# Bias rows, first loads and W_sg transposes put in another order at the start of an attention kernel

### What is the reference?

```python
def attention(q, k, v, s):
    scores = q @ k.T / sqrt(D)
    cum = cumsum(max(s, 0), axis=-1)
    bias = minimum(-(cum[:, :, :, None] - cum[:, :, None, :]), 0)
    scores = where(causal, -1e9, scores + bias)
    return softmax(scores) @ v

def moe(x, w_in, g_ln, w_sg, b_sg, w_out):
    u, v = split(gelu(x @ w_in))
    v_n = (v - mean) / sqrt(var + 1e-6) * g_ln
    v_s = einsum('ts,bsd->btd', w_sg, v_n) + b_sg
    return x + (u * v_s) @ w_out

def moe2(x, w_gate, w_local, w1, w2):
    # each token goes to one expert e (its own best, or the one of the token before)
    return p[e] * (relu(x @ w1[e]) @ w2[e])
```

### Which lines change?

The bias rows' constant parts are set by GpSimd instead of VectorE, two memsets of W_sg tiles are dropped, and the rows are stored right behind the second pair's loads. q of the first pair is loaded from ScalarE's queue, k from SP's. The third pair's q and k and the second pair's bias rows are loaded ahead of v, w_in and w_out. The memsets for the second set of q and k tiles go from VectorE to GpSimd. Row tiles 0 to 2 of W_sg stay in step 0 (tile 2 now in tbank), tiles 3 and 4 go between the scores of pair 0 in step 1, both through tbank.

```diff
@@ block.sync @@
+        def load_head(eng, m, u, raw, src):
+            eng.dma_start(raw[m % 2][:, 0:FULL, u, :],
+                          src[2 * m + u, 0:FULL * P, :].rearrange("(t p) d -> p t d", p=P)).then_inc(kq_in[m % 2], 16)
+
+        def load_tails(eng, m, rows, src):
+            eng.dma_start(k_raw[m % 2][rows, FULL, :, :],
+                          src[2 * m:2 * m + 2, FULL * P:S, :].rearrange("u p d -> p u d")).then_inc(kq_in[m % 2], 16)
...
             sp.dma_start(s_rows[:, :], sf).then_inc(s_in, 16)
-            load_kq(0)
+            for u in range(2):
+                load_head(sp, 0, u, k_raw, kf)
+            load_tails(sp, 0, TOP, kf)
             sp.dma_start(wsg_raw[:, 0:FULL, :],
                          w_sg[0:FULL * P, :].rearrange("(t p) n -> p t n", p=P)).then_inc(w_sg_landed, 16)
             sp.dma_start(wsg_raw[0:LAST, FULL, :], w_sg[FULL * P:S, :]).then_inc(w_sg_landed, 16)
             load_kq(1)
+            sp.wait_ge(aug_built, 6)
+            sp.dma_start(aug_k_dram, aug[:, 0, :, :]).then_inc(aug_stored, 16)
+            sp.dma_start(aug_q_dram[:, :, BOTH_ALL[0]], aug[:, 1, :, :]).then_inc(aug_stored, 16)
+            sp.dma_start(aug_q_dram[:, :, BOTH_TAIL[1]], aug[:, 1, :, TAIL]).then_inc(aug_stored, 16)
             sp.wait_ge(gate_cleared, 1)
...
-            sp.wait_ge(aug_built, 6)
-            sp.dma_start(aug_k_dram, aug[:, 0, :, :]).then_inc(aug_stored, 16)
...
             sp.wait_ge(aug_stored, 48)
             sp.wait_ge(consts, 2)
             load_aug(0)
             sp.wait_ge(k2_copied, 1)
             load_aug_k(0)
+            sp.wait_ge(k_turned, 1)
+            load_kq(2)
+            sp.wait_ge(consts, SETS)
+            load_aug(1)
             sp.wait_ge(late_sets, 4)
             load_v(0)
             sp.dma_start(win_raw[:, :, :], w_in.rearrange("(k p) n -> p k n", p=P)).then_inc(w_in_landed, 16)
             sp.dma_start(wout_raw[:, :, :], w_out.rearrange("(k p) n -> p k n", p=P)).then_inc(w_out_landed, 16)
-            sp.wait_ge(consts, 3)
-            for m in range(1, PAIRS):
+            sp.wait_ge(k2_copied, 2)
+            load_aug_k(1)
+            load_v(1)
+            for m in range(2, PAIRS):
...
@@ block.gpsimd @@
+            nc.gpsimd.memset(aug[:, 0, 2:4, :], 1.0).then_inc(aug_built, 1)
+            nc.gpsimd.memset(aug[:, 1, 0:2, :], 1.0).then_inc(aug_built, 1)
...
+            for u in range(2):
+                nc.gpsimd.memset(q2[2 + u][:, :].bitcast(F32), 0.0).then_inc(consts, 1)
+                nc.gpsimd.memset(q1[2 + u][:, Q_ZERO[u]].bitcast(F32), 0.0).then_inc(consts, 1)
+            nc.gpsimd.memset(k2[3][TOP, :].bitcast(F32), 0.0).then_inc(consts, 1)
...
             pool.wait_ge(late_sets, 5)
-            pool.wait_ge(consts, 2)
+            pool.wait_ge(consts, SETS)
...
@@ block.scalar @@
+            for u in range(2):
+                load_head(act, 0, u, q_raw, qf)
+            load_tails(act, 0, BOTTOM, qf)
             for g in range(PAIRS + 2):
...
                     exps(0, 0, g - 1)
                     exps(0, 1, g - 1)
+                if g == 1:
+                    high_row(3)
...
                     exps(0, 2, g - 1)
+                    if g == 1:
+                        high_row(4)
...
                 if g == 0:
-                    for j in range(ST):
+                    for j in range(3):
+                        high_row(j)
...
@@ block.vector @@
-            nc.vector.memset(wsg_h[:, FULL, :].bitcast(F32), 0.0)
-            nc.vector.memset(wsg_l[:, FULL, :].bitcast(F32), 0.0)
-            nc.vector.memset(aug[:, 0, 2:4, :], 1.0)
-            nc.vector.memset(aug[:, 1, 0:2, :], 1.0).then_inc(aug_built, 2)
...
                     row_max(0, 0, g - 1)
                     row_max(0, 1, g - 1)
+                if g == 1:
+                    low_row(3)
...
                     low_k(g)
+                if g == 1:
+                    low_row(4)
...
                 if g == 0:
-                    for j in range(ST):
...
-                    for u in range(2):
-                        nc.vector.memset(q2[2 + u][:, :].bitcast(F32), 0.0)
-                        nc.vector.memset(q1[2 + u][:, Q_ZERO[u]].bitcast(F32), 0.0)
-                    nc.vector.memset(k2[3][TOP, :].bitcast(F32), 0.0).then_inc(consts, 1)
+                    for j in range(3):
+                        low_row(j)
...
@@ block.tensor @@
+            def turn_row(j):
+                k = rows_of[j]
+                for i in range(ST):
+                    r = rows_of[i]
+                    mm = turn_part(row_bank(j)[0:k, P * i:P * i + r], wsg_raw[0:r, i, P * j:P * j + k], r)
+                mm.then_inc(wsg_turned, 1)
...
+                    if g == 1:
+                        pe.wait_ge(low_done, 2)
                     scores(0, 0, a)
                     scores(0, 1, a)
+                if g == 1:
+                    pe.wait_ge(low_done, 3)
+                    turn_row(3)
                 if alive(g):
                     turn_tails(g)
...
                     scores(0, 2, a)
                     scores(0, 3, a)
+                if g == 1:
+                    pe.wait_ge(low_done, 4)
+                    turn_row(4)
...
                     if a:
                         pe.wait_ge(recip_tail, a)
+                    else:
+                        pe.wait_ge(low_done, ST)
                     turn_probs(0, 1, a)
...
                 if g == 0:
                     pe.wait_ge(w_sg_landed, 32)
-                    for j in range(ST):
...
-                    pe.wait_ge(low_done, ST)
+                    for j in range(3):
+                        turn_row(j)
```

More of the change, by code:

```diff
@@ L366, in moe_block @@
         SHARES = 16
+        SETS = 7
         FIRST_SHARES = 3
@@ L392, in moe_block, with row_bank @@
         REST_OUT = slice(3 * P, S)
+        def row_bank(j):
+            return (wide_of + [tbank[:, :, :].rearrange("p a n -> p (a n)")])[min(j, 2)]
         def alive(m):
@@ L421, in load_kq @@
             def load_kq(m):
-                b = m % 2
                 for u in range(2):
[L424 to L430, removed]
+                    load_head(sp, m, u, k_raw, kf)
+                    load_head(sp, m, u, q_raw, qf)
+                load_tails(sp, m, TOP, kf)
+                load_tails(sp, m, BOTTOM, qf)
             def load_v(m):
@@ L461, in _ @@
                 sp.dma_start(wgate[:, :, E:E + 1], w_local.rearrange("(k p) e -> p k e", p=P)).then_inc(misc_in, 16)
-            sp.wait_ge(aug_built, 6)
-            sp.dma_start(aug_k_dram, aug[:, 0, :, :]).then_inc(aug_stored, 16)
-            sp.dma_start(aug_q_dram[:, :, BOTH_ALL[0]], aug[:, 1, :, :]).then_inc(aug_stored, 16)
-            sp.dma_start(aug_q_dram[:, :, BOTH_TAIL[1]], aug[:, 1, :, TAIL]).then_inc(aug_stored, 16)
             sp.wait_ge(aug_stored, 48)
@@ L474, in _ @@
             sp.dma_start(wout_raw[:, :, :], w_out.rearrange("(k p) n -> p k n", p=P)).then_inc(w_out_landed, 16)
-            sp.wait_ge(consts, 3)
-            for m in range(1, PAIRS):
-                if m >= 2:
-                    sp.wait_ge(scored[1][3], m - 1)
+            sp.wait_ge(k2_copied, 2)
+            load_aug_k(1)
+            load_v(1)
+            for m in range(2, PAIRS):
+                sp.wait_ge(scored[1][3], m - 1)
                 load_aug(m)
-                if m + 1 < PAIRS and m >= 1:
+                if m + 1 < PAIRS:
                     sp.wait_ge(k_turned, m)
@@ L484, in _ @@
                 load_aug_k(m)
-                if m >= 2:
-                    sp.wait_ge(av_done[0], m - 1)
+                sp.wait_ge(av_done[0], m - 1)
                 load_v(m)
@@ L541, in weights @@
                     nc.gpsimd.tensor_copy(wsg_l[BOTTOM, FULL, :], wsg_l[TOP, FULL, :].bitcast(F32)).then_inc(consts, 1)
-                    pool.wait_ge(consts, 5)
+                    pool.wait_ge(consts, SETS + 2)
                     pool.wait_ge(w_in_landed, 16)
@@ L557, in _ @@
                 if alive(m):
-                    if m == 1:
-                        pool.wait_ge(consts, 3)
                     pool.wait_ge(tails_high, m + 1)
@@ L627, in last_probs_out, with high_row @@
                 nc.scalar.copy(pT4[m % 2][:, :], tbank[:, 1, :]).then_inc(last_left, 1)
+            def high_row(j):
+                act.wait_ge(wsg_turned, j + 1)
+                nc.scalar.copy(wsg_h[0:rows_of[j], j, :], row_bank(j)[0:rows_of[j], 0:S]).then_inc(high_done, 1)
+            for u in range(2):
+                load_head(act, 0, u, q_raw, qf)
+            load_tails(act, 0, BOTTOM, qf)
             for g in range(PAIRS + 2):
@@ L658, in _ @@
                 if g == 0:
-                    for j in range(ST):
-                        act.wait_ge(wsg_turned, j + 1)
-                        nc.scalar.copy(wsg_h[0:rows_of[j], j, :],
-                                       wide_of[j % 2][0:rows_of[j], 0:S]).then_inc(high_done, 1)
+                    for j in range(3):
```

(12 more changed lines are left out.)

### Where does the old version spend its time?

The page is one execution under the profiler, slowest core; times in us unless marked ns, Lnnn a source line. Parts: engine busy times, 40 slices in busy tenths (PEclk is TensorE's granted clock), DMA queues, the critical chain, the costliest instruction groups (busy, mean ns, idle before and its releaser), DMA issues.

```text
span 785.4 us, 15260 instructions
## 1 busy us (share of the span) xinstructions
PE 728.8 (93%) x5003; PEld 637.0 (81%) x5004; DVE 459.5 (59%) x1020; ACT 343.7 (44%) x747; POOL 200.9 (26%) x377
## 2 busy tenths in 40 slices
PE   4599999999979999999999979999999999999892
PEld 3598888888868999989999958788888888887771
DVE  7588999888635626526436466754646556463221
ACT  2377787778635116125043270552515525251110
POOL 4259888765330000000000002112121221212112
PEclk9899999999999999999999997999999999999997
DMA  7732343332000000000005076552616536101010
GB/s 165 224 80 66 80 95 69 84 88 66 17 16 1 1 1 1 1 1 1 2 1 215 25 268 243 189 212 98 240 58 230 195 110 236 60 16 55 19 53 13
DMA packets 80940, 70.57 MB, mean 90 GB/s; under 512 B 61358, under 2 KB 61358, under 8 KB 80848
## 3 DMA queue, kind: packets, MB, share of 16 engines
q1 hardware_dynamic: 76880, 58.52, 24.1%
q0 software_dynamic: 4000, 11.28, 4.4%
HBM read 59.72 MB, written 11.90 MB: 91 GB/s over the span
## 4 chain that ended last, share of the span: by engine, by line
PE 87%; DVE 5%; issue 2%; POOL 2%; DMA 2%; ACT 1%; SPq 1%; POOLq 0%; DVEq 0%; ACTq 0%
PE sbank L1221 26%; PE sbank L1804 11%; PE sbank L1806 10%; PE sbank L1805 10%; PE tbank L806 5%; PE sbank L835 3%; PE sbank L836 3%; PE obank L806 3%; PE obank L879 3%; PE obank L885 2%; PE tbank L1829 1%; PE tbank L1789 1%; PE obank L1829 1%; PE obank L890 1%; PE sbank L1507 1%
## 5 line engine op out<-in xcount | busy, mean ns | idle before, releaser
L1602 POOL DMA_INDIRECT out_dram<-y,sid x25 | 25.3, 1010 | 218.0 <-DVE y L1765 214.8
L1804 PE MATMUL sbank<-w_high,xsT_h 128*128 x184 | 74.0, 402 | 2.0 <-DVE xsT_l L1729 1.8
L1320 DVE TENSOR_TENSOR w_low<-w_low,w_high (+1 forms) x64 | 74.0, 1217 | 0.4 <-ACT w_high L1671 0.3
L1591 POOL COPY gid<-slots 128x1 int32 (+1 forms) x25 | 7.3, 293 | 260.0 <-DVE slots L1498 253.2
L610 ACT ACTIVATE probs<-sbank,nmax 128x128 f32<-128x128 f32 (+3 forms) x128 | 67.3, 534 | 11.7 <-DVE nmax L713 11.4
L1806 PE MATMUL sbank<-w_low,xsT_h 128*128 x184 | 71.9, 390 | 0.0
L1805 PE MATMUL sbank<-w_high,xsT_l 128*128 x184 | 71.7, 390 | 0.0
L1804 PE MATMUL sbank<-w_high,hidT_h 128*128 x176 | 71.0, 403 | 0.2
L835 PE MATMUL sbank<-k,q 128*128 128x256 f32 (+1 forms) x192 | 69.3, 372 | 0.9 <-ACT probs L610 0.9
L1806 PE MATMUL sbank<-w_low,hidT_h 128*128 x176 | 68.8, 391 | 0.0
L1805 PE MATMUL sbank<-w_high,hidT_l 128*128 x176 | 68.5, 389 | 0.0
(11 more groups left out here) (267 smaller groups left out, 1953.4 us busy)
## 6 DMA issues: line engine op xcount, KB each, us to landing
w_low<-in_moe_w_dram SPq DMA_DIRECT2D x16, 2048.0 KB, 10.8
k_raw<-in_k_dram SPq DMA_DIRECT2D x32, 128.0 KB, 2.6
q_raw<-in_q_dram SPq DMA_DIRECT2D x32, 128.0 KB, 2.6
v_raw<-in_v_dram SPq DMA_DIRECT2D x32, 128.0 KB, 2.4
x_dram<-x SPq DMA_DIRECT2D x4, 1024.0 KB, 4.4
win_raw<-in_moe_w_in_dram SPq DMA_DIRECT2D x1, 2048.0 KB, 8.9
wsg_raw<-in_moe_w_sg_dram SPq DMA_DIRECT2D x1, 1152.0 KB, 6.1
wout_raw<-in_moe_w_out_dram SPq DMA_DIRECT2D x1, 1024.0 KB, 11.3
```

Source lines behind the costliest of these rows:

```text
L1320: nc.vector.tensor_sub(w, w.bitcast(F32), piece(w_high, high_place, i).bitcast(F32)).then_inc(wlow_done, 1)
L1804: nc.tensor.matmul(dst, xh, wh, start=first, stop=False)
```

### What were the times without the change?

| what | number |
|---|---|
| median of 3 executions (lowest, highest) | 786.33 us (785.76, 788.9) |
| the profiled execution: its own time, its span | 787.15 us, 785.4 us |
| TensorE busy over the span | 93% |
| VectorE, ScalarE, GpSimd busy over the span | 59%, 44%, 26% |
| W_sg transposes on TensorE: two row tiles, the fifth one | 2.75 us, 1.31 us |
| ScalarE's copy and VectorE's subtraction for one W_sg row tile | 0.64 us, 0.76 us |
| first q transposes of step 3 and of step 4 | at 48.81 us, at 60.25 us |
| TensorE busy from 49 to 60 us, from 72 to 95 us | 11.00 of 11 us, 23.00 of 23 us |

### Faster or slower?

Run time went down by 0.59%.

The changed kernel takes 782.16 us (median of 6, 781.58 to 784.07) against 787.49 us of the kernel before, executed beside it (median of 6, 785.76 to 788.9). The ratio is 0.9941 with a 95% interval of 0.9922 to 0.9959: 4.6 us saved, 3.2 to 6.1 by the interval.

What follows compares the result with a forecast made beforehand. TensorE was taken as the limit once the pipeline is full, so only the ramp could gain: 5.2 us from step 2 starting earlier plus 0.8 us from the clock, 6.0 us in all, giving 780.3 us, range 777.2 to 784.0.

Steps and rivals of the forecast that it cites:

- only the ramp counts: Whole kernel: once the pipeline is full TensorE has no idle time, so the change acts only on step 2's start and clock.
- First scores at 17.8 us: Ramp: the first scores start at 17.8 us instead of 22.36, with three W_sg tiles through by then.
- the first bias store at 10.3 us: SP's queue: first bias store issued at about 11.92 - 1.6 = 10.3 us instead of 13.71, three issues having left.
- 4.7 us to the first bias load: Ramp: from first bias store to first bias load 4.7 us, as before the change (18.39 - 13.71).
- 2.8 us to the scores: Ramp: about 2.8 us to issue and land the bias loads before the first scores.
- 3.5 us more for step 1: Step 1: two W_sg tiles add 2.7 us of transposes and perhaps 0.8 us of waiting for their shared bank to 9.6 us.
- 30.9 was forecast: Start of step 2: 17.8 + 9.6 + 3.5 = 30.9 us instead of 36.09, saving 5.2 us, the load no longer waited for.
- 0.8 us from the clock: Step 2: took 12.7 us against step 3's 11.4 after idle time at clock 0.50; 0.8 of these 1.3 us counted as won.
- Nothing taken back downstream: After the ramp: nothing should take back the 6.0 us saved, as TensorE stays the limit.
- 6.0 were forecast: Whole kernel: total saving of 6.0 us, from 5.2 us at step 2's start and 0.8 us from the clock.

### Why was the prediction right?

**The main cause.** The kernel became faster because TensorE no longer waits 4.13 us, at the start of the third pair's step, for a q and k load that stood behind 3 MB of weights in the same queue, and no longer works at the low clock (0.50) for 6 us behind that wait. In the kernel before, the queue had the weights and then this load:

```profile
21.41 0.60 SPq L473 DMA_DIRECT2D win_raw<-in_moe_w_in_dram  x1
...
24.65 0.40 SPq L425 DMA_DIRECT2D k_raw<-in_k_dram  x1
...
33.11 0.61 SPq L429 DMA_DIRECT2D k_raw<-in_q_dram  x1
```

The six issues of q and k took from 24.65 to 33.72 us here, 9.1 us; with nothing changed but that the weights are issued at 41 us, they took 3.4 us (24.94 to 28.31). The third pair's step ends 5.6 us earlier after the change. That is made up of the wait (4.1 us) and the low clock behind it (1.7 us, see below), of the step before it ending sooner (1.4 us, 30.57 against 31.96, in part by chance, see below), less 1.6 us that a new wait inside the step takes back. Seen as TensorE's totals up to that point, it is idle 17.1 instead of 19.3 us and busy 26.1 instead of 29.6: more of the gain is faster matmuls than lost idle time.

That the weights in front of small loads were the brake is shown by a run: in the old kernel with nothing moved but the issue of these weights, to 41 us, the fourth pair's step started at 43.11 us, against 48.81 before and 43.19 with the whole change. That run shows it for the start of this step and not for the whole time, where it gained only 1.0 us, as the fifth pair's q and k then waited behind the weights. For the whole time there is the comparison within the changed kernel: with the old order of the loads put back it gained 2.0 us, with the new order 4.6. (The difference of 2.6 us has an uncertainty of about 2.0 by the two intervals.) Each later place that was tried for the weights gave a wait elsewhere, and 0.8 to 1.2 us instead of 4.6.

**Where the bound is.** The prediction said that only the ramp counts, TensorE being full afterwards. That is right for the pairs: from 60 to 187 us TensorE waited 0.6 us in all, before and after. It is not right for the whole kernel, whose later parts leave TensorE idle for another 37 us (9 us of them from 400 to 500 us), but the change leaves these as they were (37 us after it too). In the eight traces the span ends 711.4 to 714.1 us after the start of the sixth pair's step, so what the ramp wins reaches the end to within some 1.6 us of the kernel before (713.0).

**First scores at 17.8 us.** They came at 19.23. The sum was the first bias store at 10.3 us, 4.7 us to the first bias load, 2.8 us to the scores. The last two held: 16.28 - 11.56 = 4.72, and 19.23 - 16.28 = 2.95. The first was off by 1.3 us: it took three issues out of the queue at their usual 0.5 to 0.6 us, but the queue was not limited by issues. With three loads moved to ScalarE's queue one 32 KB load of k was held for 3.40 us, and the second pair's loads were all issued at 11.52 us, against 11.92 before. The Trainium skill, DMA: Bandwidth & Descriptors, section Issuing engines are not separate DMA queues, states that loads started from several engines run on the same 16 DMA engines, and that only the issuing time is saved. The trace agrees as far as it goes: the first q transposes came at 6.01 instead of 6.56 us, and the end of the issues moved by 0.4 us. Why that one issue was held for 3.40 us no run shows.

**3.5 us more for step 1.** The prediction added 2.7 us of transposes and 0.8 us of waiting for the two W_sg tiles between the scores. In the two traces it looks like 1.7 us: first scores to the end of step 1 took 30.57 - 19.23 = 11.3 us instead of 9.6. But the two did not run at the same pace. Before, equal matmuls ran at the lower pace until 28.4 us; after, only until about 23, and the tiles, at 20.22 and 24.58 us, took 1.35 and 0.80 us, the second one at the higher pace. Two other runs kept the lower pace nearly to the end of step 1: with the two tiles between the scores it took 14.0 us (19.98 to 34.02), without them 10.9 (21.65 to 32.52). That is 3.2 us for the tiles, close to the forecast. So the term was about right, and that step 2 started at 30.57 us where 30.9 was forecast was luck: the first scores came 1.4 us too late, and TensorE's pace happened to rise early in this execution. Whether the tiles stand there mattered little: with all five put back ahead of the scores the kernel was as fast (0.9939 and 0.9941).

**0.8 us from the clock.** This term was mis-sized, and the step that it stands for came out differently. That the idle time before the step costs clock in it was right, but the size was too small: the low clock (0.50 from 36 to 42 us) cost 12.72 - 11.01 = 1.7 us, where 11.01 us is the length of that step in the two runs in which it had neither a low clock nor a wait for a load. (The prediction had compared with the next step, 11.4 us, which does more work.) In the changed kernel the clock stayed at 1.00. But the prediction overlooked that the second pair's last 9 KB of bias rows can be issued only after GpSimd's copies, at 28.5 us, and so stay behind the same 3 MB. TensorE waited 1.82 us for them and the step took 12.62 us: nearly all that the clock gave back was spent, and 0.1 us was won in place of 0.8. With the weights issued later, that wait is gone. The Trainium skill, DMA: Bandwidth & Descriptors, section Queues, rings and completion order, says that each DMA engine consumes descriptors in ring order. The trace agrees: behind the weights these rows took 6.5 us from issue to use, and the same rows of the first pair, with no weights in front, 1.9 us (17.35 to 19.23).

**Do the parts add?** The load order alone gave 0.9 us, everything else alone 2.0, both together 4.6. The 1.7 us that the sum lacks is within the three intervals taken together (about 2.4 us), so that the two help each other is not shown by the times. The traces show how they could: with the order alone the bias stores are as late as before, so the first pair's bias rows are issued at 17.98 instead of 16.28 us and everything behind them in the queue is later too, the weights at 25.6 instead of 24.0 and the second pair's last bias rows at 29.9 instead of 28.5. TensorE waited 3.51 us for those instead of 1.82. The longer wait was followed by 6 us at clock 0.50, the shorter was not: the step took 16.66 us instead of 12.62. Which piece of the rest (bias stores earlier, memsets on GpSimd, q on ScalarE's queue) gives the 2.0 us was not tried.

**Nothing taken back downstream.** This is the other part of the shortfall. The traces show 4.5 us saved where 6.0 were forecast: 0.4 us is missing at 43 us (0.3 more than forecast at the start of step 2, 0.7 less inside it), and 1.1 us behind it. The lead is 5.6 us at 43 us, 5.3 at 113 us, 4.9 at 182 us and 4.5 at the end; the four steps from 67 us took 46.2 us instead of 45.9. No wait shows for it, and it stays open; it is within the spread of executions. The time of 782.16 us is in the range, 1.9 us above the forecast, of which 1.2 are the kernel before, which took 787.49 us beside it and 786.33 when the forecast was made.

### What carries over to other kernels?

When a large load shares a queue with small ones that feed a pipeline, list every small load that will be issued while it drains, those held by a late semaphore above all, and ask of each when it is needed. Moving the large load does not remove its time in the queue (here 8 to 11 us from issue to landing for the two weights), it chooses who pays. Of the four places seen here the best was the one whose longest remaining wait, 1.82 us, was not followed by the low clock. And judge such a move by the start of a later step, where waits and clock are both in, and by the whole time, not by the wait that it removed.

### What did the runs show of the hardware?

The granted clock of the windows does not tell all of TensorE's pace. Two of the kernels, the changed one with the weights behind the second or behind the third pair's bias rows, issue the same instructions up to 32 us. The same W_sg tile, first in the former and then in the latter, took:

```profile
25.33 1.30 PE L929 MATMUL tbank<-ident,wsg_raw 128*64 128x128 f32 x5 [1.11 <-DVE wsg_l L784]
```

```profile
25.20 0.80 PE L930 MATMUL tbank<-ident,wsg_raw 128*64 128x128 f32 x5 [1.11 <-DVE wsg_l L785]
```

From there to step 2 the former took 8.7 us (34.02), the latter 6.0 (31.20), with PEclk 1.00 in both for all windows from 16 to 46 us. The durations of equal matmuls (0.41 us against 0.28 for 256 columns) show the lower and the higher pace where the column does not. In step 1, when TensorE has gaps, the moment at which the pace rises thus differed between two executions of the same instructions, worth some 2.7 us here, and a single trace cannot rank two orders of the ramp that differ by less. Nor is the fall behind a wait certain: 2.60 us of waiting in one run were followed by clock 0.50, 2.55 us in another were not.
